# A fused attention and two-stage expert kernel: first mean and root moved into attention, the last two steps' turns and weighings placed between the first products

## The chip, the cores and the metric

One Trainium2 chip, one core of it. The metric is the time of one execution on the device in microseconds, as the median of the runs. TensorE multiplies matrices, VectorE, ScalarE and GpSimd work elementwise, SyncE issues all transfers here. TensorE writes to PSUM (8 banks), the rest lies in SBUF. In the profile PE is TensorE, DVE is VectorE, ACT is ScalarE, POOL is GpSimd, SP is SyncE.

## What is computed

Three stages, each on the output of the one before, everything in float32:

```python
# attention: 4 batches, 8 heads, 576 positions, head size 64
scores = q @ k.T / 8, masked to a window of 32 (heads 0-3)
         or to every 4th of the last 128 positions (heads 4-7)
attn = exp(scores - rowmax) / (rowsum + 1e-9);  x = attn @ v      # -> 2304 x 512
# gated layer, 512 -> 1536 -> 512
xn = x / sqrt(mean(x * x) + 1e-6) * rms_g
x = (silu(xn @ w_gate) * (xn @ w_val)) @ w_out
# 8 experts, 512 -> 1024 -> 512, weights P from 8 rounds of row and column scaling
out = sum_e P[:, e] * (relu(x @ w1[e]) @ w2[e])
```

## The kernel before

**Order.** Every engine has its own list of instructions, written out by hand; semaphores (`wait_ge`) tie them together. Nothing is planned at run time: an instruction that waits holds up all behind it on its engine.

**Attention** runs in 16 steps `t` (batch t // 4, pair of heads t % 4), as a pipeline three steps deep. For step t, TensorE makes the scores (`scores`, L692 and L696, in two halves), VectorE the row maxima (`maxima`), ScalarE the exponentials (`exps`, L994) in the following step, VectorE the row sums and their inverses (`sum_rows`), GpSimd the division (`normalise` on that engine, L501, in three thirds). Three steps later TensorE turns the result (`turn`, L711, transposes a third into bank 4 or 5), ScalarE copies it to SBUF (`copy_turned`, L1005), and TensorE weighs the rows of v with it (`weigh`, L726). VectorE writes x (`write_x`, L1341 and L1345), GpSimd squares it (`squares_of`, L513), and VectorE adds the squares of the four pairs (`add_squares_of`, L1353). `turn` waits for the division and for free banks, `weigh` for the copy and for `write_x` of the step before.

**The root.** `mean_squares(part)` (L738) sums the squares over the features by matmuls with a constant: part 0 for the first 768 tokens (12 matmul records), part 1 for the rest (24). `root(part)` on ScalarE (L1012) takes the square root, which needs another function table than the exponential. `invert_rms` (L1358) inverts it, `spread` (L752) lays it over the partitions on TensorE, and `normalise` on VectorE (L1366) multiplies x by it and by rms_g.

**Gated layer.** Tokens go in three pairs of tiles of 384, the 1536 hidden features in units of 256; unit k has a gate chain `gate1(k)` (q = 2k), a val chain `val1(k)` (q = 2k + 1), and, one unit later, the down products `down1`. A chain is a Strassen-like scheme of seven products P1, P5, U2, C11, U3, C12, C21 instead of eight. Each is six matmuls of 128x384 (L801 to L803), since every operand is split into an upper, rounded part (ScalarE) and a lower part, the difference (VectorE). The operands for x of the first pair are named in `X_FIRST = (B11, T1_, T2_, B21, T3, B22, T4)`: two are parts of x itself (B11, B21, B22) and the T ones are sums, made by GpSimd (`sum_x2`, L597 to L610) and, the second, by VectorE. `split_x2` (L1069) is the upper part, `leave_x2` (L1400) the lower one. U2 goes on from a copy of P1's result that ScalarE makes (`seed`, L1074), C12 and C21 need `copy_p5` (L1079), `copy_u2` (L1084), `sum_c22` (L1432) and `sum_c12` (L1438).

Weights are treated alike: GpSimd makes four sums of a unit (`sum_gate`, `sum_val`, L519 to L530), ScalarE the upper parts (`upper_gate`, `upper_val`, L1017; `upper_out`, L1048), VectorE the lower ones (`leave_gate`, `leave_val`, L1371; `leave_out`, L1393). For unit 0 this is done in attention, in the steps that `GATE_SUMS`, `GATE_UPPER`, `GATE_LOWER` and the like name.

**Behind attention** TensorE does: mean_squares(0), two turns of step 13, spread(0) and spread(1), the third turn, weighing of step 13, the turns of step 14; gate1(0); weighing of step 14, turns and weighing of step 15; val1(0), with mean_squares(1) ahead of U3; then gate1(1). The later units and the experts follow and are not touched.

Of the kernel before, what the change touches and what calls it, by code (L numbers as in the profile page):

```python
# [14 lines left out]
P = 128  # L15
# [4 lines left out]
PAIRS = H // 2  # L20
# [58 lines left out]
BLOCKS = ((0, 6, 0), (6, 18, 6))  # L79
# [10 lines left out]
def build(nc, qT, kT, v_win, w_gate1, w_val1, w_out1, rms_g, w_gate2, w1, w2, out):  # L90
    with ExitStack() as ctx:
# [225 lines left out]
        def _(sp):  # L317
# [68 lines left out]
            def store_last(i):  # L386
# [5 lines left out]
            load_qk(0)  # L392
            load_qk(1)
            load_v(0)
            load_v(1)
            sp.dma_start(g_col[:], rms_g.rearrange("(c p) -> p c", p=P),
                         allow_slow_non_contiguous=True).then_inc(small_loaded, 16)
            sp.dma_start(route_raw[:], w_gate2.rearrange("(c p) e -> p c e", p=P),
                         allow_slow_non_contiguous=True).then_inc(small_loaded, 16)
            for c in range(2, PAIRS):  # L400
                load_qk(c)
                load_v(c)
# [5 lines left out]
            for t in range(PAIRS, STEPS):  # L408
                if t + 3 < STEPS:
                    load_qk(t + 3)  # L410
                load_v(t)
# [34 lines left out]
        def _(pool):  # L446
# [109 lines left out]
            for t in range(STEPS + 1):  # L556
# [71 lines left out]
            for k in range(UNITS1):  # L628
# [12 lines left out]
                if k + 1 < UNITS1:  # L641
                    sum_gate(k + 1)
                    sum_val(k + 1)
                else:
                    sum_w1(0)
# [31 lines left out]
        def _(pe):  # L677
# [25 lines left out]
            def turn(t, part):  # L703
# [27 lines left out]
            def mean_squares(part):  # L731

                first, last, bank = BLOCKS[part]
                pe.wait_ge(squares_ready, (PAIRS - 1) * (B if part else 2))
                if part == 0:
                    pe.wait_ge(exp_ready, STEPS - 1)
                for j in range(first, last):
                    done = nc.tensor.matmul(ps[:, bank, j - first:j - first + 1], sumsq[:, j * P:(j + 1) * P], mean_w[:, 0:1],  # L738
                                            start=True, stop=True)
                done.then_inc(mean_ready, 1)  # L740

            def spread(t):

                if t < 2:
                    pe.wait_ge(rstd_ready, 1)
                else:
# [60 lines left out]
            def chain(q, x_slot, w_slot, seeded_bank, opening, x_waits=None):  # L807

                for n, (a, b) in enumerate(PRODUCTS, 1):
# [5 lines left out]
                    elif isinstance(q, int) and q == 1 and n == U3:  # L815
                        mean_squares(1)
# [13 lines left out]
                    product(a, b, bank, n in (P1, P5), x_slot, w_slot)  # L830

# [36 lines left out]
            for k in range(UNITS1):  # L868
                gate1(k)
                if k == 0:  # L870
                    for part in range(THIRDS):
                        weigh(STEPS - 2, part)
                    for part in range(THIRDS):
                        turn(STEPS - 1, part)
                    for part in range(THIRDS):
                        weigh(STEPS - 1, part)
                else:
# [107 lines left out]
        def _(act):  # L985
# [22 lines left out]
            def root(part):  # L1008

                first, last, bank = BLOCKS[part]  # L1010
# [708 lines left out]
```

## Time and profile before

| | |
|---|---|
| median of 3 runs | 2074.93 us (2074.74 to 2075.22) |
| the profiled execution, its own time | 2075.47 us |
| its span, first to last instruction | 2073.7 us |
| busy: TensorE, VectorE, ScalarE, GpSimd | 2021.6, 1354.4, 798.0, 617.6 us |
| mean granted clock of TensorE | 0.991 |

The profile is one execution. All positions below are microseconds from the start of the span. An idle time in brackets is what the engine waited ahead of that instruction, with the instruction that released it. Matmuls overlap, so the distance between the starts of two is their true cost, and the duration of one is longer.

### The profile page before, as it was taken

Reading aid. Unit: us, or ns where it says so; the run is one execution under the profiler, and the core shown is the slowest. Engines: PE = TensorE matmul, PEld = TensorE weight load, DVE = VectorE, ACT = ScalarE, POOL = GpSimd, SP = SyncE. Lnnn points to the kernel's source line nnn. Section 1 sums busy time; section 2 is a strip of 40 time slices with the busy share of each in tenths; the row PEclk is TensorE's granted clock in tenths of the full one; section 3 lists DMA queues with packets and bytes.
Section 4 is the critical chain, followed back from the end, with each engine's and each line's share of the span. In section 5 each row is a group of like instructions: output and inputs, shape, how many; then the busy total and the mean of one; then the engine's idle time right before and its main releaser. Section 6 shows DMA issues by size and latency. Waiting matters only on the chain.

```text
span 2073.7 us, 31124 instructions
## 1 busy us (share of the span) xinstructions
PE 2021.6 (97%) x11382; PEld 1852.2 (89%) x11382; DVE 1354.4 (65%) x2083; ACT 798.0 (38%) x1558; POOL 617.6 (30%) x597
## 2 busy tenths in 40 slices
PE   7869999999999999999999999999999999999999
PEld 5669999999989898998998998999998998998997
DVE  5947877778748655555555555555557777777776
ACT  4645545555432332332332332332334334344342
POOL 5644444444322112112112112112123333333331
PEclk9979999999999999999999999999999999999999
DMA  9501211222101101101101101101103121221221
GB/s 229 154 11 62 72 61 61 68 75 70 43 21 41 41 21 40 40 20 40 40 20 40 40 20 40 40 20 40 41 21 122 64 78 61 68 73 61 72 70 61
DMA packets 85576, 117.66 MB, mean 57 GB/s; under 512 B 5120, under 2 KB 56832, under 8 KB 85504
## 3 DMA queue, kind: packets, MB, share of 16 engines
q1 hardware_dynamic: 85504, 116.69, 17.5%
q8 instruction: 46, 0.75, 0.1%
q14 instruction: 26, 0.21, 0.0%
HBM read 111.95 MB, written 4.72 MB: 56 GB/s over the span
## 4 chain that ended last, share of the span: by engine, by line
PE 91%; DVE 4%; issue 2%; POOL 1%; DMA 1%; SPq 0%; ACT 0%; DVEq 0%; POOLq 0%; ACTq 0%
PE ps L801 15%; PE ps L803 15%; PE ps L802 15%; PE ps L791 15%; PE ps L792 15%; PE ps L790 15%; PE ps L696 1%; DVE act_lo L1459 1%; PE ps L726 0%; PE ps L711 0%; DMA w_raw<-w_gate 0%; POOL expo L501 0%; DVE x L1400 0%; DMA q_pad<-qT 0%; DVE row_max L1318 0%
## 5 line engine op out<-in xcount | busy, mean ns | idle before, releaser
L801 PE MATMUL ps<-x,w_hi 128*128 128x384 f32 x1848 | 625.7, 339 | 19.2 <-ACT ps L1074 9.9
L803 PE MATMUL ps<-x,w_lo 128*128 128x384 f32 x1848 | 622.0, 337 | 0.0
L802 PE MATMUL ps<-x,w_hi 128*128 128x384 f32 x1848 | 621.6, 336 | 0.0
L1567 DVE SCALAR_TENSOR_TENSOR acc<-ps,prob,acc 128x512 f32<-128x512 f32 x528 | 382.9, 747 | 169.1 <-PE ps L792 169.1
L790 PE MATMUL ps<-w_hi,h_hi 128*128 128x512 f32 x1152 | 449.5, 390 | 4.4 <-DVE acc L1567 4.4
L792 PE MATMUL ps<-w_hi,h_lo 128*128 128x512 f32 x1152 | 450.5, 391 | 0.0
L791 PE MATMUL ps<-w_lo,h_hi 128*128 128x512 f32 x1152 | 450.3, 391 | 0.0
L801 PEld LDWEIGHTS ps<-x,w_hi 128*128 128x128 f32 x1848 | 349.1, 189 | 31.6 <-ACT ps L1074 8.5
L1432 DVE TENSOR_TENSOR y_c<-ps,y_c 128x384 f32<-128x384 f32 x132 | 73.4, 556 | 438.9 <-PE ps L803 438.8
L1074 ACT ACTIVATE ps<-ps 128x384 f32<-128x384 f32 x132 | 62.7, 475 | 756.8 <-PE ps L803 756.8
L802 PEld LDWEIGHTS ps<-x,w_hi 128*128 128x128 f32 x1848 | 349.5, 189 | 2.5
L803 PEld LDWEIGHTS ps<-x,w_lo 128*128 128x128 f32 x1848 | 349.2, 189 | 0.0
L519 POOL TENSOR_TENSOR w_sum<-w_raw 128x256 f32<-128x256 f32 x82 | 62.3, 759 | 876.7 <-DMA w_raw<-w 809.2
L790 PEld LDWEIGHTS ps<-w_hi,h_hi 128*128 128x128 f32 x1152 | 216.7, 188 | 48.5 <-issue 3.9
L792 PEld LDWEIGHTS ps<-w_hi,h_lo 128*128 128x128 f32 x1152 | 216.5, 188 | 45.3
L791 PEld LDWEIGHTS ps<-w_lo,h_hi 128*128 128x128 f32 x1152 | 216.5, 188 | 43.2
L587 POOL TENSOR_TENSOR w_lo<-w_raw,w_hi 128x1024 fp32r<-128x1024 f32 x64 | 153.7, 2402 | 309.1 <-ACT w_hi L1152 309.1
L1480 DVE TENSOR_TENSOR w_lo<-w_raw,w_hi 128x512 fp32r<-128x512 f32 (+1 forms) x128 | 127.3, 1034 | 1.5 <-ACT w_hi L1144 1.4
L1157 ACT ACTIVATE h_hi<-ps 128x384 fp32r<-128x384 f32 x192 | 94.0, 490 | 60.3 <-PE ps L803 58.5
L1537 DVE SCALAR_TENSOR_TENSOR h_lo<-ps,h_hi 128x384 fp32r<-128x384 f32 x192 | 105.3, 548 | 0.1
L790 PE MATMUL ps<-act_hi,w_hi 128*128 128x384 f32 x288 | 96.6, 335 | 0.0
L791 PE MATMUL ps<-act_lo,w_hi 128*128 128x384 f32 x288 | 96.3, 334 | 0.0
(148 smaller groups left out, 2301.7 us busy)
## 6 DMA issues: line engine op xcount, KB each, us to landing
w_raw<-w SPq DMA_DIRECT2D x128, 512.0 KB, 4.2
w_raw<-w_gate SPq DMA_DIRECT2D x18, 512.0 KB, 4.9
val_raw<-w_val SPq DMA_DIRECT2D x18, 512.0 KB, 3.6
w_raw<-w_out SPq DMA_DIRECT2D x18, 512.0 KB, 3.8
v_t<-v_win SPq DMA_DIRECT2D x16, 432.0 KB, 6.1
k_t<-kT SPq DMA_DIRECT2D x16, 288.0 KB, 3.8
q_pad<-qT SPq DMA_DIRECT2D x32, 144.0 KB, 5.9
result<-acc SPq DMA_DIRECT2D x5, 768.0 KB, 3.9
```

The costliest lines, as they stand in the source:

```text
L587: nc.gpsimd.tensor_tensor(w2_lo[slot][:], w2_raw[:], w2_hi[slot][:].bitcast(F32), ALU.subtract).then_inc(w2_ready, 1)
L790: nc.tensor.matmul(dst, wh, xh, start=(m == 0), stop=False)
L791: nc.tensor.matmul(dst, wh, xl, start=False, stop=False)
L792: last = nc.tensor.matmul(dst, wl, xh, start=False, stop=(m == n - 1))
L801: nc.tensor.matmul(dst, hi, x_hi, start=(opens and c == 0), stop=False, skip_group_check=True)
L802: nc.tensor.matmul(dst, hi, x_lo, start=False, stop=False, skip_group_check=True)
L803: last = nc.tensor.matmul(dst, lo, x_hi, start=False, stop=(c == HALF_D - 1), skip_group_check=True)
L1157: nc.scalar.activation(h_hi[:, par, side, f, :], src, ACT.Relu).then_inc(h_hi_ready, 1)
L1432: nc.vector.tensor_tensor(y_c22[:], ps[:, bank, 0:TS], y_c22[:], ALU.add).then_inc(c22_ready, 1)
L1480: last = nc.vector.tensor_tensor(lo, raw, hi.bitcast(F32), ALU.subtract)
L1537: nc.vector.scalar_tensor_tensor(out=h_lo[:, par, side, f, :], in0=src, scalar=0.0, in1=h_hi[:, par, side, f, :].bitcast(F32), op0=ALU.max ...
L1567: nc.vector.scalar_tensor_tensor(out=o, in0=y, scalar=weight, in1=o, op0=ALU.mult, op1=ALU.add).then_inc(o_free, 1)
```

## The change

It does four things.

1. SyncE's order of loads is one loop: k and q of step t, then v of step t - 2; the two small loads behind step 1's, and the first gate, val and out weights behind those of t = 7, 9 and 11 (before: v of steps 0 and 1 ahead of k and q of step 2, the three weights together behind k and q of step 6). The sums and splits of the first weights move three to four steps on with them.
2. mean_squares(0) stands in step 14 on TensorE, ahead of the third turn of step 11, and writes beside that turn's result in bank 5. root(0) stands in ScalarE's step 14 behind the exponentials and ahead of the third copy; invert_rms(0) in VectorE's step 15.
3. The turns of step 14 and its weighing follow P5 of the first gate chain, the turns of step 15 follow C11, its weighing U3. The other engines' orders follow. w_out's first lower part is made by GpSimd behind attention. mean_squares(1) goes from the first val chain to the second gate chain, behind P5; root(1) and invert_rms(1) go with it.
4. GpSimd makes the second unit's gate sums ahead of the squares of steps 12 to 15.

```diff
-GATE_SUMS, VAL_SUMS = (4, 5), (6, 7)
-GATE_UPPER, GATE_LOWER = {5: (0,), 6: (1, 2)}, {7: (0, 1), 8: (2,)}
-VAL_UPPER, VAL_LOWER = {7: (0,), 8: (1, 2)}, {9: (0, 1), 10: (2,)}
-OUT_UPPER, OUT_LOWER = 10, 11
+GATE_SUMS, VAL_SUMS = (7, 8), (9, 10)
+GATE_UPPER, GATE_LOWER = {8: (0,), 9: (1, 2)}, {10: (0, 1), 11: (2,)}
+VAL_UPPER, VAL_LOWER = {10: (0,), 11: (1, 2)}, {12: (0, 1), 13: (2,)}
+OUT_UPPER = 14
+ROOT_AT = 14
-BLOCKS = ((0, 6, 0), (6, 18, 6))
+BLOCKS = ((0, 6, TURNED_BANKS[1], THIRD * P), (6, 18, 6, 0))
 # SyncE
-            load_qk(0)
-            load_qk(1)
-            load_v(0)
-            load_v(1)
...
-            for t in range(PAIRS, PAIRS + 3):
-                load_qk(t)
-            load_gate(0)
-            load_val(0)
-            load_out(0)
...
+            for t in range(STEPS + 2):
+                if t < STEPS:
+                    load_qk(t)
+                if t >= 2:
+                    load_v(t - 2)
...
+                elif t == 7:
+                    load_gate(0)
+                elif t == 9:
+                    load_val(0)
+                elif t == 11:
+                    load_out(0)
 # GpSimd
+            squares_of(STEPS - 5)
+            leave_out(0)
             pool.wait_ge(xn_ready, DC)
             sum_x2(0, (0,))
+            normalise(STEPS - 2)
+            sum_x2(0, (2,))
             normalise(STEPS - 1)
-            squares_of(STEPS - 4)
-            sum_x2(0, (2, 3))
-            for t in range(STEPS - 3, STEPS):
+            sum_x2(0, (3,))
+            sum_gate(1)
+            for t in range(STEPS - 4, STEPS):
                 squares_of(t)
 # TensorE
+                if (t, part) == (ROOT_AT - 3, THIRDS - 1):
+                    mean_squares(0)
...
-            mean_squares(0)
-            turn(STEPS - 3, 0)
-            turn(STEPS - 3, 1)
             spread(0)
             spread(1)
-            turn(STEPS - 3, 2)
+            for part in range(THIRDS):
+                turn(STEPS - 3, part)
             for part in range(THIRDS):
                 weigh(STEPS - 3, part)
-            for part in range(THIRDS):
-                turn(STEPS - 2, part)
+            def last_steps(n):
+                if n == P5 or n == C11:
+                    for part in range(THIRDS):
+                        turn(STEPS - 2 if n == P5 else STEPS - 1, part)
+                if n == P5 or n == U3:
+                    for part in range(THIRDS):
+                        weigh(STEPS - 2 if n == P5 else STEPS - 1, part)
...
-                    elif isinstance(q, int) and q == 1 and n == U3:
-                        mean_squares(1)
...
                     product(a, b, bank, n in (P1, P5), x_slot, w_slot)
+                    if isinstance(q, int) and q == 0:
+                        last_steps(n)
+                    elif isinstance(q, int) and q == 2 and n == P5:
+                        mean_squares(1)
 # ScalarE, attention
                 if t >= 1:
                     exps(t - 1, FIRST_BANK, TILES)
+                if t == ROOT_AT:
+                    act.wait_ge(transposed, THIRDS * (t - 2))
+                    root(0)
+                    copy_turned(t - 3, 2)
 # ScalarE, unit 0
-                    split_x2(0, X_FIRST[:2])
+                    split_x2(0, X_FIRST[:3])
                     act.wait_ge(xn_ready, 2 * DC)
+                    seed(0, GATE_BANK)
+                    split_x2(0, X_FIRST[3:4])
+                    copy_p5(0)
                     for part in range(THIRDS):
                         copy_turned(STEPS - 2, part)
-                    seed(0, GATE_BANK)
-                    split_x2(0, X_FIRST[2:4])
-                    copy_p5(0)
                     split_x2(0, X_FIRST[4:5])
                     copy_u2(0, GATE_BANK)
+                    for part in range(THIRDS):
+                        copy_turned(STEPS - 1, part)
                     split_x2(0, X_FIRST[5:])
+                if k == 1:
+                    root(1)
                 gate_silu(k, 0)
 # VectorE
+                if t == ROOT_AT + 1:
+                    invert_rms(0)
+            maxima(STEPS - 1)
+            write_x(STEPS - 4)
+            normalise(0, (0, 1))
+            normalise(1, (0, 1))
+            sum_rows(STEPS - 2)
+            normalise(1, (2, 3))
-            leave_x2(0, X_FIRST[:1])
+            leave_x2(0, X_FIRST[:2])
...
+            normalise(0, (2, 3))
+            write_x(STEPS - 3)
+            leave_x2(0, X_FIRST[2:3])
             sum_rows(STEPS - 1)
+            leave_x2(0, X_FIRST[3:5])
+            write_x(STEPS - 2)
+            leave_x2(0, X_FIRST[5:6])
+            add_squares_of(STEPS - 5)
+            leave_x2(0, X_FIRST[6:])
```

Behind these, VectorE's unit 0 has `write_x(15)`, `add_squares_of(13)`, the lower gate parts of unit 1, `add_squares_of(14)`, and at its end `add_squares_of(15)`; `invert_rms(1)` stands in unit 1 behind the first chain's sums.

## Rows read from the trace of the kernel before

**Rows 1.** The page: busy time, share of the span and instructions of TensorE.
```profile
PE 2021.6 (97%) x11382; PEld 1852.2 (89%) x11382; DVE 1354.4 (65%) x2083; ACT 798.0 (38%) x1558; POOL 617.6 (30%) x597
```

**Rows 2.** Windows: busy time (instructions), granted clock, DMA engines' share, GB/s.
```profile
5.59:21.55 15.96, 9.87 (x121) 7.31 (x121) 5.43 (x9) 4.51 (x19) 5.59 (x14) 0.79 1.02 216
21.55:45.86 24.31, 20.82 (x334) 16.11 (x332) 14.22 (x26) 15.64 (x52) 14.18 (x20) 0.93 1.03 251
45.86:90.33 44.47, 39.21 (x666) 30.18 (x664) 41.46 (x62) 30.43 (x101) 32.08 (x35) 1.00 0.61 164
...
94.42:150.95 56.53, 37.32 (x269) 33.88 (x270) 31.14 (x43) 23.62 (x46) 28.66 (x33) 0.79 0.08 26
...
150.95:243.00 92.05, 92.05 (x533) 91.54 (x533) 69.80 (x113) 46.99 (x87) 37.50 (x34) 1.00 0.18 58
```

**Rows 3.** The chain that ended last: start, duration, what.
```profile
8.47 7.91 DMA q_pad<-qT
...
22.35 9.17 DMA w_raw<-w_gate
```

**Rows 4.** TensorE in attention: start, duration, work [idle before, releaser].
```profile
16.52 0.56 PE L692 MATMUL ps<-mask,spread_b 128*128 128x480 bf16 x1 [4.75 <-DMA q_pad<-qT]
...
33.68 1.17 PE L711 MATMUL ps<-ident,expo 128*96 128x128 f32 x6 [3.34 <-POOL expo L501]
...
75.75 0.37 PE L692 MATMUL ps<-mask,spread_b 128*128 128x480 bf16 x1
...
80.46 0.37 PE L692 MATMUL ps<-mask,spread_b 128*128 128x480 bf16 x1
```

**Rows 5.** VectorE in attention, the last of the five splits.
```profile
73.11 1.69 DVE L1393 TENSOR_TENSOR w_lo<-w_raw,w_hi 128x1024 fp32r<-128x1024 f32 x1
```

**Rows 6.** TensorE between attention and the second gate chain.
```profile
98.32 1.60 PE L752 MATMUL ps<-ident,rstd 128*128 128x128 f32 x12 [1.78 <-DVE rstd L1358]
...
106.23 0.73 PE L711 MATMUL ps<-ident,expo 128*96 128x128 f32 x3 [3.98 <-ACT expo_t L1005]
106.61 0.67 PE L801 MATMUL ps<-x,w_hi 128*128 128x384 f32 x1
...
118.09 0.69 PE L801 MATMUL ps<-x,w_hi 128*128 128x384 f32 x1 [4.02 <-DVE x L1400]
...
127.89 0.45 PE L801 MATMUL ps<-x,w_hi 128*128 128x384 f32 x1
...
139.24 0.69 PE L801 MATMUL ps<-x,w_hi 128*128 128x384 f32 x1 [8.01 <-ACT ps L1074]
...
143.25 3.06 PE L738 MATMUL ps<-mean_w,sumsq 128*128 128x1 f32 x24
```

**Rows 7.** ScalarE in the same stretch.
```profile
100.80 1.28 ACT L994 ACT_TABLE_LOAD   x1
102.09 2.19 ACT L994 ACTIVATE expo<-ps,neg_max 128x96 f32<-128x96 f32 x9
104.11 0.90 ACT L1069 ACTIVATE x<-acc 128x768 fp32r<-128x768 f32 x1
...
137.75 1.06 ACT L1017 ACTIVATE w_hi<-w_sum 128x1024 fp32r<-128x1024 f32 x1 [9.65 <-POOL w_sum L530]
```

**Rows 8.** GpSimd there, and w_out's lower part further on.
```profile
101.57 1.81 POOL L597 TENSOR_TENSOR first_sum<-acc 128x768 f32<-128x768 f32 x1 [1.62 <-DVE acc L1366]
...
117.18 1.85 POOL L513 TENSOR_TENSOR square<-acc 128x576 f32<-128x576 f32 x1
...
172.11 2.40 POOL L581 TENSOR_TENSOR w_lo<-w_raw,w_hi 128x1024 fp32r<-128x1024 f32 x1 [3.38 <-ACT w_hi L1048]
```

**Rows 9.** VectorE in the same stretch.
```profile
99.30 4.29 DVE L1366 SCALAR_TENSOR_TENSOR acc<-ps,g_col,acc 128x384 f32<-128x384 f32 x8 [1.03 <-PE ps L752]
...
117.95 1.90 DVE L1400 TENSOR_TENSOR x<-acc,x 128x768 fp32r<-128x768 f32 x1
119.77 0.94 DVE L1400 TENSOR_TENSOR x<-first_sum,x 128x768 fp32r<-128x768 f32 x1
```

More of the change, by code:

```diff
@@ L390, in store_last @@
                 sp.dma_start(out_form(2, i, out[n * P:(n + 1) * P, :]), out_tile(2, i)).then_inc(stored, 16)
-            load_qk(0)
-            load_qk(1)
-            load_v(0)
-            load_v(1)
[L396 to L402, printed above, removed]
-            for t in range(PAIRS, PAIRS + 3):
-                load_qk(t)
-            load_gate(0)
-            load_val(0)
-            load_out(0)
[L408 to L411, printed above, removed]
+            for t in range(STEPS + 2):
[3 more added lines that the diff above has]
+                    load_v(t - 2)
+                if t == 1:
+                    sp.dma_start(g_col[:], rms_g.rearrange("(c p) -> p c", p=P),
+                                 allow_slow_non_contiguous=True).then_inc(small_loaded, 16)
+                    sp.dma_start(route_raw[:], w_gate2.rearrange("(c p) e -> p c e", p=P),
+                                 allow_slow_non_contiguous=True).then_inc(small_loaded, 16)
+                elif t == 7:
[4 more added lines that the diff above has]
+                    load_out(0)
             for k in range(1, UNITS1):
@@ L554, in squares_of @@
                 squares(t // PAIRS, t % PAIRS)
-            for t in range(STEPS + 1):
+            for t in range(STEPS):
                 if t >= 5:
@@ L731, in mean_squares @@
             def mean_squares(part):
-                first, last, bank = BLOCKS[part]
+                first, last, bank, col = BLOCKS[part]
                 pe.wait_ge(squares_ready, (PAIRS - 1) * (B if part else 2))
-                if part == 0:
-                    pe.wait_ge(exp_ready, STEPS - 1)
                 for j in range(first, last):
-                    done = nc.tensor.matmul(ps[:, bank, j - first:j - first + 1], sumsq[:, j * P:(j + 1) * P], mean_w[:, 0:1],
+                    done = nc.tensor.matmul(ps[:, bank, col + j - first:col + j - first + 1], sumsq[:, j * P:(j + 1) * P], mean_w[:, 0:1],
                                             start=True, stop=True)
@@ L814, in chain @@
                         open_columns(VAL_BANK)
-                    elif isinstance(q, int) and q == 1 and n == U3:
-                        mean_squares(1)
+                    elif isinstance(q, int) and q == 0 and n == P5:
+                        pe.wait_ge(exp_ready, STEPS)
                     if x_waits is not None:
@@ L869, in _ @@
                 gate1(k)
[L870 to L877, printed above, removed]
+                if k:
                     down1(k - 1)
@@ L1008, in root @@
             def root(part):
-                first, last, bank = BLOCKS[part]
+                first, last, bank, col = BLOCKS[part]
                 act.wait_ge(mean_ready, part + 1)
-                nc.scalar.activation(rstd[:, first:last], ps[:, bank, 0:last - first], ACT.Sqrt, bias=eps_rms[:, 0:1]
+                nc.scalar.activation(rstd[:, first:last], ps[:, bank, col:col + last - first], ACT.Sqrt, bias=eps_rms[:, 0:1]
                                      ).then_inc(rms_ready, 1)
@@ L1121, in _ @@
                     exps(t - 1, 0, FIRST_BANK)
-                if t >= 3:
+                if t >= 3 and t != ROOT_AT:
                     copy_turned(t - 3, 2)
@@ L1131, in _ @@
                     upper_out(0)
-            root(0)
-            for part in range(THIRDS):
-                copy_turned(STEPS - 3, part)
+            copy_turned(STEPS - 3, 0)
+            copy_turned(STEPS - 3, 1)
             exps(STEPS - 1, 0, TILES)
+            copy_turned(STEPS - 3, 2)
             def split_w1_unit(m, slot):
@@ L1211, in _ @@
                     gate_silu(k, n)
-                if k == 0:
-                    for part in range(THIRDS):
-                        copy_turned(STEPS - 1, part)
                 if k + 1 < UNITS1:
@@ L1231, in _ @@
                     upper_out(k)
-                else:
-                    root(1)
                 upper_hidden(k, (0, 1))
@@ L1406, in add_squares_of @@
                     add_squares(t // PAIRS, t % PAIRS)
-            for t in range(STEPS + 1):
+            for t in range(STEPS):
                 if t >= 1:
@@ L1420, in _ @@
                     leave_val(0, VAL_LOWER[t])
-                if t == OUT_LOWER:
-                    leave_out(0)
-            invert_rms(0)
-            for half in ((0, 1), (2, 3)):
-                for t in range(2):
-                    normalise(t, half)
+                if t == ROOT_AT + 1:
[6 more added lines that the diff above has]
+            normalise(1, (2, 3))
             def sum_c22(q, bank):
@@ L1499, in _ @@
                 if k == 0:
-                    write_x(STEPS - 2)
                     write_x(STEPS - 1)
-                    for t in range(STEPS - 3, STEPS):
-                        add_squares_of(t)
+                    add_squares_of(STEPS - 3)
+                elif k == 1:
+                    invert_rms(1)
                 if k:
```

16 lines of the change are left out of this document (9 added, 7 removed).

## The prediction

> **What bounds the kernel now.** I read the busy table first: TensorE is busy for 97% of the span, so only TensorE's idle or slowly clocked stretches can be won [rows 1]. Then the busy time by stage, cut where TensorE starts a step's scores. From 150.95 us, where the second gate product chain starts, TensorE is full at clock 1.00. All that can be won lies ahead of it: attention (to 94.42) and the stage from there to 150.95, which lasts 56.53 us, has TensorE busy for 37.32 (idle 19.21) and a mean clock of 0.79 [rows 2]. I call the end of the last attention step M, at 94.42.
>
> The chain of work then names the waits of the start: the transfer of q for step 2, issued at 8.47, lands 7.91 us later, and the load of the first gate weights takes 9.17 us and ends at 31.5, under GpSimd's sum, in front of whose program order the normalisation of step 2 stands still [rows 3]. On TensorE these are the start of step 2 at 16.52 and a gap of 3.34 us ahead of 33.68 [rows 4].
>
> In the stage behind attention TensorE's gaps are 1.78 (for the root), 3.98, 4.02 (for operands of the first chain) and 8.01 us (for a seed that ScalarE copies), with 1.4 in smaller ones [rows 2, 6]. The 8.01 is ScalarE's: it stands behind the rounding of the next gate weights, which waited 9.65 us for GpSimd's sums [rows 7]; those came after the squares of steps 13 to 15. Behind the long gaps the clock is at its lower level: the 12 matmuls from 139.24 to 143.25 take 0.33 us each [rows 6], where the 533 from 150.95 on take 92.05/533 = 0.173 [rows 2], which is 1.2 against 2.4 GHz. The stage's idle 19.2 us and, from its total, some 9 us of slow clock: 56.5 - 19.2 - 9 leaves about 28.5 of work, of which 4.4 are the two mean products.
>
> **The change, part by part. Order of the loads.** The queue of SyncE puts k and q of step 2 ahead of v of steps 0 and 1 (2 x 432 KB), and the gate weights behind k and q of step 7. In 5.59 to 21.55 us the transfers move 216 GB/s with all DMA engines busy [rows 2]. 864 KB at 216 GB/s are 4.0 us: step 2 starts near 12.5 in place of 16.5. Afterwards each step needs 576 KB of k and q and 432 KB of v, 4.7 us at that rate, and TensorE's own step is 4.71 us (75.75 to 80.46) [rows 4]: both give the same pace. Step 3 can start at 12.5 + 4.7 = 17.2, step 7 at about 36.4; before it was 45.86 [rows 2]. That is 9.4 us, of which 4 come from step 2 and the rest from the gate load's wait and the low clock behind it. The gate load is issued when the weighing in TensorE's step 4 has freed a place of v, near 27.6, and needed near 36, 8.4 us for a transfer that took 9.17 in a crowded queue: hidden, or 1 us short. Bounds: 3 us (nothing but part of step 2) to 10.
>
> **Splits of the first weights.** They move three steps on; each step with one is longer on VectorE. Before, five (the last 1.69 us [rows 5], the others alike) went with 44.47 us for the eight steps from 45.86 to 90.33 [rows 2], 6.8 over 8 x 4.71. The fifth, w_out's, goes to GpSimd behind attention, where 128x1024 costs 2.40 [rows 8], beside TensorE's wait for x. Four remain: 5.4 us, gain 1.4 (0 to 2.5).
>
> **Root inside attention.** The 12 mean matmuls cost 3.06/24 x 12 = 1.5 us of TensorE in either place, but now lie in step 14, before M: +1.4. ScalarE puts a table load of 1.28 us, the root and the copy between the two exponentials: the copy is ready about 0.3 us after TensorE wants it. The load back for the exponentials falls in step 15, beside TensorE's scores, and ends its exponentials near M. Added before M: 1.4 + 0.3 + 0.2 = 1.9 (1.4 to 4). Row: the exponentials start at 102.09, where the load from 100.80 ends [rows 7]. The Trainium skill (ScalarE: Activation LUTs, What ACT_TABLE_LOAD costs) adds a drain of about 1.38 us to each switch of set; this trace does not show one, and by the page the sum would be 2.8 us worse, an estimate of 2052, inside the forecast's own range.
>
> M is then at 94.4 - 9.4 - 1.4 + 1.9 = 85.5 (range 82 to 92).
>
> **The stage behind M.** Times from M now, durations by [rows 8, 9]: two-input VectorE operations of 128x768 take 0.94 alone and 1.90 beside GpSimd's squares of 117.18; I take 1.1 to 1.2. The root being ready, the spreads run at 0 to 1.4, and VectorE's first four normalising products (0.54 each) end at 4.4, where before they began at 4.9. GpSimd finishes step 13's division and step 11's squares, then w_out (1.5 to 3.9), and makes the first sum by 6.3 (1.81). ScalarE has copies and nine exponentials to 5.0, rounds the first operand by 6.15 and the second by 7.05; VectorE's lower parts are done at 8.6 and 9.7. So the first product starts at 8.65; before it was 106.6 - 94.4 = 12.2. The turns of step 14 follow the second product (its division on GpSimd ends at 9.0), wait there for ScalarE's copy until 13.8, and the third product starts at 15.1, the fourth at 16.2. The turns of step 15 end at 18.5, the fifth product at 19.55, weighing at 20.8; the sixth waits for VectorE's operand (21.1), the seventh for its operand and the sum before it (23.8). The val chain starts at 24.9; before it was 127.9 - 94.4 = 33.5.
>
> GpSimd now sums the next gate weights at 19.4 to 22.2, ahead of squares 12 to 15. ScalarE rounds them by 27.3, just as the second val product ends (27.85), and the seed is there at 28.3: the gap of 8.01 becomes 0.5. The second gate chain starts at 33.6. To that I add 2 us for a stretch at the lower clock, since the gaps of 2.8 us and about 2 us lie close together; the 1.78 gap of before cost no clock, the 3.98 one did [rows 6]. So 35.6 (31 to 42), against 56.5.
>
> **Behind it.** mean_squares(1) moves into the second gate chain, a further 3.06 us [rows 6] that before lay ahead of 150.95. It waits for the last squares, in VectorE's order behind the val chain's last product (35.3), and TensorE comes to it at 35.7: no wait, or 1 us. ScalarE has both root and two table loads there, so the spread within the first down products comes about 1 us late. Queued behind the mean are only TensorE's products; their seed is already made. Sum 4.
>
> **Sum.** Before, 150.95. After, 85.5 + 35.6 + 3.1 + 1.0 = 125.2. Gain 25.8 us. The profiled execution took 2075.47 (span 2073.7), the median of the runs is 2074.93, half a microsecond less; from the median it is 2049. A difference under 0.2% (4.1 us) I count as no change.
>
> **Rivals.**
> *The start gives nothing for long.* Transfers set the pace of steps 2 to 7 as before, since each step's v still has to land, and the gate load, now behind more transfers, comes late to GpSimd again. For it: all 16 DMA engines are busy to 45.86 at 216 to 251 GB/s [rows 2]. Against: before, val and out weights (1 MB, 4 us) were in front too, and they now come after step 8. The gain of 9.4 becomes 3: 2055.5, range 2053 to 2059. Chance 0.15.
> *GpSimd and VectorE hold each other up.* In the new stage GpSimd has some 19 us of work beside VectorE's twelve two-input operations of the chain. At 1.90 for each rather than 1.15 it is 9 us more: 2058 (2055 to 2062). For it, the rows of 117.18, 117.95 and 119.77 [rows 8, 9]; against, some of VectorE's operations read PSUM and not two tiles of SBUF, and much of GpSimd's work lies where VectorE waits. By the Trainium skill (SBUF — State Buffer, Who interferes with whom), an operation of VectorE with two SBUF inputs is blocked by a GpSimd one that reads SBUF, whichever comes second; the trace agrees, 1.90 against 0.94. Chance 0.15.
> *Only the waits move.* The sum of the gaps stays at 19 because each product between turns waits anew for copies or operands, and the start's gain is spent on root and table loads in attention. 2071 to 2079. For it, ScalarE's queue has turns, rounding and seeds in one order; against, each of the long gaps had one named cause that is moved away. Chance 0.03.
> *Slower.* TensorE's clock stays at its lower level in the interleaved stage and beyond it: small turns and short gaps between the products. Each 128x384 matmul at that level costs 0.33 - 0.173 = 0.157 us more. The gain of 26 is gone after 164 matmuls, and slower by over 0.2% means 190: past the 84 of the first two chains, the second gate chain's 42 and the down products' 48, into the second val chain; 2080 at 200. For it: the stage's mean clock of 0.79. Against: in attention, where turns and weighings alternate with short gaps (39.21 us busy of 44.47), it is 1.00 [rows 2]. Chance 0.03.
> *All waits hidden.* Start 10, stage 31: 2042 to 2044. Chance 0.04.
>
> **The numbers.** The forecast, 2049 with 2044 to 2055 as its own range, has 0.60. The range 2042 to 2060 takes in the rivals on its side up to their middle values. Faster by over 0.2%: 0.60 + 0.15 + 0.15 + 0.04 = 0.94. Within 0.2%: most of the third rival, 0.03. Slower: 0.03.
>
> **What would show each step.** Step 2's scores near 12.5, step 7's near 36, M near 85.5. Root's table load inside attention and a single short wait for the third copy of step 11. First product 8 to 9 us behind M, val chain near 25, second gate chain near 36, with no gap above 3 us. The seed of the first val chain not behind GpSimd. 24 mean matmuls behind the second product of the second gate chain. From there the same distances to the end as before. A gate load that lands after GpSimd wants it, VectorE's 128x768 operations near 1.9, or a gap for a copy above 3 us would make the prediction too low; a clock of 1.00 all through, too high.

## The result, and the profile after

2059.96 us (median of 4 executions, 2059.00 to 2062.44) against 2074.97: a ratio of 0.9928, interval 0.9913 to 0.9942. The kernel is 15.0 us faster; the forecast was 25.9. In a later series of rounds it stood at 0.9934 (0.9921 to 0.9948), 2061.6 us. The profiled execution is the slowest of the first four: 2062.44 us, span 2060.6. The busy table of its page:

```profile
PE 2022.6 (98%) x11382; PEld 1853.7 (90%) x11382; DVE 1357.0 (66%) x2082; ACT 798.3 (39%) x1558; POOL 620.4 (30%) x598
```

By stage, cut as in [rows 2] at the starts of steps 3, 7 and 15, at the end of attention, at the second gate chain and its first down product; the first window begins at before's 5.59, and step 0 starts at 6.08 here (busy time and instructions by engine, clock, DMA share, GB/s):

```profile
5.59:16.48 10.89, 8.34 (x121) 5.82 (x121) 6.42 (x11) 5.24 (x20) 5.59 (x14) 1.00 1.02 219
16.48:39.87 23.39, 20.75 (x332) 16.67 (x333) 12.76 (x23) 12.90 (x48) 10.29 (x15) 0.93 1.05 235
39.87:88.67 48.80, 42.27 (x678) 32.86 (x676) 40.03 (x61) 33.73 (x106) 36.40 (x41) 0.97 0.77 184
92.98:128.39 35.41, 27.45 (x234) 24.65 (x234) 29.05 (x39) 19.76 (x42) 26.66 (x28) 0.90 0.13 40
128.39:142.65 14.26, 13.42 (x68) 13.10 (x67) 8.18 (x13) 8.03 (x14) 6.46 (x7) 0.76 0.01 1
```

Step 7 starts at 39.87, before at 45.86: 6.0 us gained. But from there to step 15 it takes 48.80 us where before took 44.47. The DMA engines are busy for 0.77 of that stretch, before for 0.61. M, the end of attention, is at 93.41 - 0.43 = 92.98, and was 94.42: the whole of parts 1 and 2 brought 1.4 us. The stage from M to the second gate chain lasts 35.41 us and was 56.53: 21.1 us gained. The second gate chain with the mean in it takes 14.26 us to the first down product, and took 7.29. At that product the lead over before is 158.24 - 142.65 = 15.6 us; at the end of the span it is 13.1.

TensorE in attention (start, duration, work, idle before and releaser; compare [rows 4]):

```profile
12.21 0.38 PE L694 MATMUL ps<-mask,spread_b 128*128 128x480 bf16 x1 [0.83 <-ACT expo L999]
...
16.48 0.36 PE L694 MATMUL ps<-mask,spread_b 128*128 128x480 bf16 x1 [0.41 <-DMA q_pad<-qT]
...
27.95 0.74 PE L730 MATMUL ps<-expo_t,v_t 96*64 96x64 f32 x17
31.18 0.62 PE L730 MATMUL ps<-expo_t,v_t 96*64 96x64 f32 x7 [2.48 <-issue]
...
47.33 0.74 PE L730 MATMUL ps<-expo_t,v_t 96*64 96x64 f32 x17
50.14 0.45 PE L730 MATMUL ps<-expo_t,v_t 96*64 96x64 f32 x7 [2.07 <-issue]
```

Step 2 starts at 12.21 and step 3 at 16.48, as forecast and a little better. Then the 24 matmuls of one weighing are cut: 17 run, TensorE stands 2.48 us with "issue" as the releaser, which is to say with none, and 7 follow, in step 5. In step 8 the same happens behind the same 17, for 2.07 us. No row of data ends these gaps. The transfers between 28 and 31.2 us, by queue (packets, MB, share of 16 engines):

```profile
q1 hardware_dynamic: 267, 0.71, 99.8%
q8 instruction: 1, 0.02, 2.7%
```

One packet of the instruction queue lies in it, among loads that take 99.8% of the engines. By the packet records of the trace it runs from 28.27 to 29.68, and TensorE goes on at 31.18, 1.5 us behind its end. The packet of the second gap runs from 47.56 to 48.69, again 1.5 us ahead of the 50.14 at which TensorE goes on. Below I call such a gap a stand, and what one packet brings a block.

ScalarE, to compare with [rows 7] and for the root: the table load, root and third copy in step 14, the load back, and the rounding of the next gate weights, with no wait ahead of it, and the seed.

```profile
85.48 1.28 ACT L1017 ACT_TABLE_LOAD   x1
86.77 0.27 ACT L1017 ACTIVATE rstd<-ps,eps_rms 128x6 f32<-128x6 f32 x1
86.94 0.47 ACT L1010 ACTIVATE expo_t<-ps 96x384 f32<-96x384 f32 x1
...
89.43 1.28 ACT L999 ACT_TABLE_LOAD   x1
...
120.92 1.05 ACT L1022 ACTIVATE w_hi<-w_sum 128x1024 fp32r<-128x1024 f32 x1
122.51 0.47 ACT L1079 ACTIVATE ps<-ps 128x384 f32<-128x384 f32 x1 [0.55 <-PE ps L811]
```

TensorE behind M, to compare with [rows 6]:

```profile
93.41 1.58 PE L755 MATMUL ps<-ident,rstd 128*128 128x128 f32 x12 [0.43 <-ACT expo L999]
...
98.69 0.57 PE L730 MATMUL ps<-expo_t,v_t 96*64 96x64 f32 x12 [1.36 <-ACT expo_t L1010]
101.66 0.66 PE L809 MATMUL ps<-x,w_hi 128*128 128x384 f32 x1 [2.41 <-DVE x L1408]
...
118.39 0.41 PE L809 MATMUL ps<-x,w_hi 128*128 128x384 f32 x1 [1.83 <-DVE y_c L1442]
...
123.04 0.44 PE L809 MATMUL ps<-x,w_hi 128*128 128x384 f32 x1 [0.62 <-ACT ps L1079]
...
131.48 3.29 PE L740 MATMUL ps<-mean_w,sumsq 128*128 128x1 f32 x24 [0.84 <-DVE sumsq L1361]
134.63 0.67 PE L809 MATMUL ps<-x,w_hi 128*128 128x384 f32 x1
```

The gap of 8.01 us ahead of the seeded product is 0.62, and no gap reaches 2.5: where before has 3.98 for a copy and 4.02 for an operand, the longest of either kind are 1.36 and 2.41. All idle time of the stage is 35.41 - 27.45 = 8.0 us, and was 19.2. GpSimd's sums of the next gate weights start at 112.92, where before ScalarE waited for them until 137.75 [rows 7]; the first row here is looked at further on:

```profile
97.25 1.80 POOL L594 TENSOR_TENSOR first_sum<-acc 128x768 f32<-128x768 f32 x1
...
112.92 0.73 POOL L516 TENSOR_TENSOR w_sum<-w_raw 128x256 f32<-128x256 f32 x1
```

The clock is at its lower level behind the 24 mean matmuls, and again at three places further on in this execution:

```profile
134.63:140.50 5.87, 5.87 (x19) 5.87 (x20) 0.79 (x1) 3.51 (x5) 0.37 (x1) 0.50 0.00 0
252.00:260.00 8.00, 5.24 (x22) 4.95 (x21) 5.79 (x10) 3.10 (x6) 1.99 (x2) 0.79 0.40 132
566.00:574.00 8.00, 8.00 (x49) 7.15 (x48) 2.62 (x6) 2.64 (x5) 0.38 (x1) 0.79 0.01 4
1556.00:1564.00 8.00, 6.12 (x27) 5.83 (x26) 4.91 (x6) 2.83 (x5) 1.86 (x2) 0.79 0.20 56
```

In the same part of its span, before had one such stretch, from 580 to 588:

```profile
580.00:588.00 8.00, 8.00 (x49) 7.38 (x48) 2.69 (x7) 2.78 (x5) 0.50 (x2) 0.79 0.01 4
```

### The profile page after: what moved, and what is told of

Same layout as the page of the kernel before. It is cut to its first block, busy times and chain, and to the rows that moved or that the text cites. A ratio compares the mean times of both kernels' runs of the same rounds, so it can differ in the third digit from the quotient of the medians.

```text
span 2060.6 us, 31129 instructions
## 1 busy us (share of the span) xinstructions
PE 2022.6 (98%) x11382; PEld 1853.7 (90%) x11382; DVE 1357.0 (66%) x2082; ACT 798.3 (39%) x1558; POOL 620.4 (30%) x598
## 4 chain that ended last, share of the span: by engine, by line
PE 92%; DVE 4%; issue 2%; POOL 1%; ACT 0%; DMA 0%; SPq 0%; DVEq 0%; POOLq 0%; ACTq 0%
PE ps L809 15%; PE ps L811 15%; PE ps L810 15%; PE ps L800 15%; PE ps L799 15%; PE ps L798 15%; PE ps L698 1%; PE ps L715 1%; DVE act_lo L1469 1%; PE ps L730 1%; DVE x L1408 0%; DMA q_pad<-qT 0%; POOL expo L498 0%; DVE row_max L1326 0%; DVE acc L1585 0%
## 5 line engine op out<-in xcount | busy, mean ns | idle before, releaser
L800 PE MATMUL ps<-act_hi,w_lo 128*128 128x384 f32 x288 | 96.3, 334 | 0.0
```

The lines of the kernel that those rows point to most:

```text
L800: last = nc.tensor.matmul(dst, wl, xh, start=False, stop=(m == n - 1))
```

## Experiments

The ratio is to the kernel before of the same rounds; runs without one are a single execution. M and the stages are read from each kernel's own trace, as above.

**1. The loads alone.** The kernel before with part 1 (loads in the new order, first weights' sums and splits later; w_out's lower part on VectorE in step 15).

```diff
 # before.py
-load_qk(0); load_qk(1); load_v(0); load_v(1) ... load_gate(0); load_val(0); load_out(0) ...
+for t in range(STEPS + 2): load_qk(t); load_v(t - 2) ...
-GATE_SUMS, VAL_SUMS = (4, 5), (6, 7)
+GATE_SUMS, VAL_SUMS = (7, 8), (9, 10)
```

> The kernel before with part 1 of the change alone: the new order of loads and the first weights' sums and splits three steps later; root, turns and sums behind attention as before. Theory (code fetch): the order of loads gains what step 2 gains, about 4 us, and loses most of the rest, because TensorE now stands still in the middle of the weighing of step 2 (17 of 24 matmuls done) and again in that of step 5, 2 to 2.5 us each, each followed by a stretch at the lower clock; M (end of attention on TensorE) near 91, 3 to 4 us ahead of before's 94.4, and the time 2071, within 0.3% of before. Rival (the forecast's own term, the loss coming from the root in attention): M near 84 and the time near 2064.

2075.34 us (12 executions, 2071.3 to 2078.7), ratio 0.9997 (0.9986 to 1.0009): no gain at all. Its trace has both stands, 2.42 and 2.34 us, with 7 of 24 matmuls left behind each:

```profile
30.10 0.45 PE L722 MATMUL ps<-expo_t,v_t 96*64 96x64 f32 x7 [2.42 <-issue]
```

Step 15 starts at 87.84 and M is at 92.3, 2.1 us ahead of before, where 3 to 4 were expected. The stage behind gives that back; w_out's split, which I had put in front of the inversion of the root, may be a part of that (the wait for the root is 2.93 us here, before 1.78 [rows 6]), so this run says less of the stage than of attention.

**2. All but the loads.**

```diff
 # after.py
-for t in range(STEPS + 2): ...        # and GATE_SUMS ... OUT_UPPER as after
+load_qk(0); load_qk(1); load_v(0) ... # and GATE_SUMS ... OUT_LOWER as before
```

> The changed kernel with part 1 undone: loads and first weights in before's order, w_out's lower part on VectorE inside attention; all else as changed. Theory: the stage behind M is what gains. M is before's 94.4 plus 2 to 3 for mean and root in attention, so 97; from M to the second gate chain 35 us as in the changed kernel against 56.5; about 2063 to 2065. Rival (the stage gains only because loads and weights lie elsewhere): the stage takes over 42 us and the time is near 2072.

2062.80 us (6 executions), ratio 0.9935 (0.9918 to 0.9951), within its interval the changed kernel's. M at 95.44, the second gate chain at 130.36: 34.9 us, so the stage's gain does not depend on the loads. It also means that the new order of loads, with its stands, gave the changed kernel nothing that these times show. TensorE behind M:

```profile
95.88 1.57 PE L758 MATMUL ps<-ident,rstd 128*128 128x128 f32 x12 [0.44 <-ACT expo L1002]
...
125.02 0.44 PE L812 MATMUL ps<-x,w_hi 128*128 128x384 f32 x1 [0.62 <-ACT ps L1082]
```

From the start of step 14 to M it takes 10.35 us, before 8.97: the mean and root in attention cost 1.4. The changed kernel takes the same 10.35.

**3. A longer warm-up.** It moves everything behind it on TensorE by 16 matmul records and 16 weight loads.

```diff
-WARM_UP = 8
+WARM_UP = 16
```

> The changed kernel with 16 instead of 8 warm-up products, 16 matmul records and 16 weight loads more ahead of everything on TensorE. Theory (the stands in mid-weighing are TensorE's instruction stream, fetched in blocks of fixed size): they move to 16 matmuls earlier in the stream, so the stand of step 5 comes after 1 of the 24 matmuls of that weighing and not after 17, and so does the one of step 8. Rival (something of the data, a late copy or a slow access): both stay behind matmul 17 of 24.

2053.49 us in one execution. Neither outcome came exactly: the weighing of step 5 now has no stand within it, and the next stands are behind 3 and 2 of the 12 matmuls of a later third, 1.04 us each:

```profile
34.38 0.28 PE L730 MATMUL ps<-expo_t,v_t 96*64 96x64 f32 x3
35.70 0.50 PE L730 MATMUL ps<-expo_t,v_t 96*64 96x64 f32 x9 [1.04 <-issue]
```

From matmul 1 of step 5's weighing to the first of these places there are 126 matmul records, each with its weight load: 252 instructions. Between the two stands of the changed kernel lie three steps of 83 records, 498 instructions, twice that. So the places lie some 250 instructions apart, and which of them costs time differs. The block of the place expected here had landed at 24.85, before step 5 began (25.39); those of the two stands landed at 34.07 and 50.57, 1.6 and 1.4 us ahead of the ends of the stands. M is at 86.3.

**4. Twelve warm-up products.**

```diff
-WARM_UP = 8
+WARM_UP = 12
```

> The changed kernel with 12 warm-up products: 8 matmul records and 8 weight loads more ahead of everything on TensorE. Theory: the stands move 8 matmuls forward in the stream, so those of steps 5 and 8 come behind matmul 9 of 24, or, where the block is there by then, the next one, a block of 256 instructions on, shows. Rival (a place in the data): behind 17 of 24 as before.

2062.46 us in one execution, no better than the changed kernel. Both stands come behind matmul 9 of 24, 8 ahead of where they were, 3.0 us each:

```profile
27.85 0.50 PE L730 MATMUL ps<-expo_t,v_t 96*64 96x64 f32 x9
31.39 1.12 PE L730 MATMUL ps<-expo_t,v_t 96*64 96x64 f32 x15 [3.04 <-issue]
...
47.29 0.50 PE L730 MATMUL ps<-expo_t,v_t 96*64 96x64 f32 x9
50.81 0.68 PE L730 MATMUL ps<-expo_t,v_t 96*64 96x64 f32 x15 [3.02 <-issue]
```

**5. Smaller loads.** It leaves most of v of batches 1 to 3 unread, so its output is another.

```diff
+cols = 2 * TILES * DH if b == 0 else 2 * DH
-sp.dma_start(v_t[...], v_win[..., c, :, :] ...)
+sp.dma_start(v_t[...][:, 0:cols], v_win[..., c, :, 0:cols] ...)
```

> The changed kernel in which the v loads of batches 1 to 3 bring only the first ninth of their columns (the rest of v is left as it is from batch 0, so the output is another): from step 4 on some 380 KB less per step. Theory (the code block is late because its transfer shares 16 full DMA engines with the loads): the blocks arrive in time or nearly, no stand over 1 us in steps 5 to 8, and M is near 86, 6 to 7 us ahead of the changed kernel's 92.9. Rival (the fetch itself is slow, full DMA engines or not): both stands stay at 2 to 2.5 us and M is at 91 to 93.

2054.34 us in one execution. No weighing is cut in two by a stand; step 7 starts at 37.29 and M is at 86.8. The weighing of step 5 still takes longer than the others, 1.33 us for its 24 matmuls where others take 0.92, so a block was some 0.4 us late there. Its windows (columns as above):

```profile
26.20:36.00 9.80, 9.35 (x164) 7.47 (x164) 8.09 (x14) 6.80 (x24) 5.09 (x7) 1.00 1.04 246
36.00:60.00 24.00, 22.59 (x370) 16.94 (x366) 21.53 (x32) 17.45 (x56) 22.14 (x28) 1.00 0.61 178
```

The clock is 1.00 in both. In the first window the DMA engines are still full (1.04), and the packet of step 5's block takes 1.27 us, not much less than the 1.41 of the changed kernel; but it begins as step 5 does (26.64 and 26.65), where in the changed kernel it began 2.0 us behind (28.27 and 26.22). So it was the start of the transfer that came late; its length hardly grew. In step 8, where the share is lower, its packet begins 1.3 us ahead of the step, and in the changed kernel 2.0 behind. The first stand varies by itself: with the same instructions in attention it was 2.48, 2.07, 2.07, 0.99 and 0.73 us in five executions (the changed kernel twice, experiments 8, 6 and 7), the second 2.07, 2.55, 2.33, 2.43 and 1.71. One execution with 0.4 and none is outside both rows, and clearly so for the second only.

**6. The last adding of squares sooner.**

```diff
                 hide(k, 1)
+                if k == 0:
+                    add_squares_of(STEPS - 1)
                 sum_c12(2 * k + 1)
```

> The changed kernel with only the last adding of squares moved two VectorE operations sooner. Theory: the gap of 0.84 us ahead of the mean matmuls goes; whether the stretch at the lower clock behind them goes too tells whether that gap or the mean matmuls themselves make it: theory says the mean matmuls (one column each), so 128x384 matmuls behind them still start 0.32 us apart for some microseconds. Rival: with the gap gone they start 0.17 apart at once.

2057.49 us in one execution, whose M is at 89.9, 3.1 us ahead of the changed kernel's in front of anything that the edit touches; so the time does not say what the edit is worth. The wait directly ahead of the mean is gone, but 0.70 us of it stand one product earlier, since the sum that the second product needs is now late. The slow matmuls behind the mean stay, for a shorter time (to 135.7):

```profile
128.80 0.44 PE L809 MATMUL ps<-x,w_hi 128*128 128x384 f32 x1 [0.70 <-DVE u_c L1448]
...
129.96 2.87 PE L740 MATMUL ps<-mean_w,sumsq 128*128 128x1 f32 x24
132.69 0.67 PE L809 MATMUL ps<-x,w_hi 128*128 128x384 f32 x1
```

**7. One mean product.** It leaves out 11 of the 12 token blocks of the mean.

```diff
-for j in range(first, last):   ... mean_w[:, 0:1]
+for j in range(first, first + 1):   ... mean_w[:, 0:12]      # part 1 only
```

> The changed kernel in which mean_squares(1) is one product of 12 columns in place of 12 products of one column; it leaves out the sums of 11 of the 12 token blocks, so the roots are others. Theory: TensorE's 3 us become 0.2, and since the gap ahead stays (it grows to about 1 us at most), the clock stays at its upper level: second gate chain to down products in 8.5 to 9 us where the changed kernel took 14.3. Rival (the gap lowers the clock): the matmuls behind it still start 0.32 us apart and the stretch takes over 10.5 us.

2058.63 us in one execution (M at 91.9). The gap of 0.85 stays, the clock stays up; second gate chain to down products 8.77 us:

```profile
127.37 0.34 PE L810 MATMUL ps<-x,w_hi 128*128 128x384 f32 x1
...
130.48 0.39 PE L741 MATMUL ps<-mean_w,sumsq 128*128 128x12 f32 x2 [0.85 <-DVE sumsq L1362]
...
136.14 0.33 PE L799 MATMUL ps<-act_hi,w_hi 128*128 128x384 f32 x1
```

So the gap alone does not lower the clock. In experiment 6 the clock fell with the row and without the gap directly ahead, which points at the row of 24 one-column matmuls; the next experiment shows that the row alone does not do it either.

**8. The sums behind the squares**, part 4 mostly undone.

```diff
 # GpSimd
-sum_gate(1)
-for t in range(STEPS - 4, STEPS):
-    squares_of(t)
+for t in range(STEPS - 4, STEPS - 1):
+    squares_of(t)
+sum_gate(1)
+squares_of(STEPS - 1)
```

> The changed kernel with part 4 mostly undone: the second unit's gate sums behind the squares of steps 12 to 14 on GpSimd and ahead of step 15's only. Theory: the squares of step 14 wait for VectorE's adding of step 13, so the sums start near 122 and end near 125 in place of 117; ScalarE's rounding and the seed behind it are 5 us later, and TensorE's gap ahead of the second val chain's third product is 5 to 6 us and not 0.6, with a stretch at the lower clock behind it; second gate chain 6 to 8 us later. Rival (the sums were not on the path any more): within 1 us of the changed kernel.

2057.75 us in one execution. The gap ahead of the seeded product is 3.65 us, not 5 to 6, and the second gate chain starts 37.1 us behind M where the changed kernel took 35.4: 1.7 us later, not 6 to 8. The val chain itself starts 1.3 us sooner after M there, which gives some of it back; less of GpSimd's work falls beside VectorE's operands in this order, but that this is the reason was not tested.

```profile
124.86 0.44 PE L810 MATMUL ps<-x,w_hi 128*128 128x384 f32 x1 [3.65 <-ACT ps L1080]
...
132.43 2.84 PE L741 MATMUL ps<-mean_w,sumsq 128*128 128x1 f32 x24
135.13 0.42 PE L810 MATMUL ps<-x,w_hi 128*128 128x384 f32 x1
```

Here the row of 24 has no gap ahead of it, and no slow matmul comes behind it: the granted clock is 1.00 from 106 to 256. From the second gate chain to the first down product it takes 10.2 us where the changed kernel took 14.26, so that product comes 47.3 us behind M and not 49.7. Of the 8.01 us gap of before, the most went without the new order on GpSimd. That order brings the second gate chain 1.7 us forward, and that it makes the whole kernel faster is not shown.

**9. Timed together.** The changed kernel again, with the longer warm-up, and with the mean in thirds:

> The changed kernel once more, beside the next two on one chip. Theory: its executions differ by several us since the stands at TensorE's code blocks (behind matmul 17 of 24) take 0.7 to 2.5 us from one execution to the next: 2057 to 2063, median 2060.

> The changed kernel with 16 warm-up products, timed. Theory: 4 to 7 us below the changed kernel of the same rounds, since the stands come where the block is nearly there (1.0 to 1.5 us instead of 2 to 2.5) and the clock stays up; ratio to before 0.990. Rival (one lucky execution): within 2 us of the changed kernel.

```diff
+WARM_UP = 16
-elif q == 2 and n == P5: mean_squares(1)
+elif q == 2 and n in (P5, U2, C11): mean_squares(1, (P5, U2, C11).index(n))
+if k == 0: add_squares_of(STEPS - 1)      # VectorE, now ahead of
 sum_c22(2 * k + 1, VAL_BANK)
```

> As the one before, with the 24 mean matmuls of part 1 in three groups of 8 behind the second, third and fourth product of the second gate chain, and the last adding of squares ahead of the val chain's first sum on VectorE. Theory: no wait ahead of them and no stretch at the lower clock behind, because no run of one-column matmuls is longer than 1 us: second gate chain to down products in 10.3 to 10.8 us where the changed kernel took 14.3 and with the longer warm-up 12.7; 2 us below the kernel with the longer warm-up. Rival (root comes later by the same amount and the spread waits for it): the gain is lost again in a gap ahead of the spread.

| | median us | range | ratio to before |
|---|---|---|---|
| changed kernel | 2061.61 | 2059.17 to 2063.93 | 0.9934 (0.9921 to 0.9948) |
| warm-up 16 | 2056.15 | 2054.08 to 2059.69 | 0.9913 (0.9899 to 0.9926) |
| warm-up 16, mean in thirds, adding sooner | 2054.64 | 2052.71 to 2058.82 | 0.9900 (0.9885 to 0.9915) |

The first stand of the changed kernel is 2.07 us here and the second 2.55; M is at 94.1, with the warm-up of 16 at 88.1. In the third kernel neither gap nor slow clock is left at the mean, and the second gate chain reaches the down products (136.46) in 9.98 us:

```profile
128.56 0.95 PE L740 MATMUL ps<-mean_w,sumsq 128*128 128x1 f32 x8
...
130.49 0.95 PE L740 MATMUL ps<-mean_w,sumsq 128*128 128x1 f32 x8
...
132.42 0.95 PE L740 MATMUL ps<-mean_w,sumsq 128*128 128x1 f32 x8
...
136.46 0.34 PE L799 MATMUL ps<-act_hi,w_hi 128*128 128x384 f32 x1
```

A kernel with the warm-up of 16 and the adding of experiment 6 had, in other rounds, 2056.31 us, ratio 0.9899 (0.9883 to 0.9915):

> The changed kernel with 16 warm-up products (TensorE's code blocks lie otherwise) and the last adding of squares two VectorE operations sooner, behind the second of the val chain's four gating products. Theory: M near 86 as with the longer warm-up alone, no wait of TensorE ahead of the 24 mean matmuls, 2053 us, ratio to before 0.989 or 0.990. Rival (the longer warm-up's single run was luck of the execution): the times lie at 2059 to 2062 as the changed kernel's.

There the two longest stands were 1.56 and 1.45 us. The longer warm-up was 5.5 us faster in the same rounds, and all four runs with it lie from 2053.5 to 2056.3. The thirds are a gain in the one trace, but the 1.5 us more cannot be told from the times.

In the eleven traces with such stands (all but experiments 2 and 5), the longest stand inside a weighing of steps 5 and 6 and the longest of steps 8 and 9 end 1.3 to 1.7 us behind the end of a packet of the instruction queue, in all 22 cases.

## Why the prediction was wrong

The direction and the size of the stage behind attention were right; attention's gain and the size of the whole were not. In the profiled execution 25.8 - 13.1 = 12.7 us are missing. Term by term:

**"Order of the loads ... That is 9.4 us", the step that failed.** Steps 2 and 3 came as forecast (12.21 and 16.48 for 12.5 and 17.2). Step 7 came at 39.87, not 36.4, a gain of 6.0 and not 9.4: there are the stand of 2.48 us in step 5 and 1.7 us of slow clock behind it, less the 0.7 that step 3 was ahead. The term took it that once the load of q and the gate load are out of the way nothing else is waited for. I had priced only the loads and engines; TensorE's own instructions are also loaded, beside loads that fill the DMA engines at 1.02 to 1.05. Experiments 3 and 4 show that the stand moves with the number of instructions ahead of it, and the packets that it ends with them; experiment 5 that it shrinks or goes with lighter loads. Before, TensorE stood 3.34 us ahead of 33.68 for GpSimd [rows 4], and the block's packet ran from 31.99 to 33.09, within that wait; removing the wait exposed the block. What is late next once a wait goes was the question to ask, and it includes the instructions themselves.

**"Four remain: 5.4 us, gain 1.4".** From step 7 to step 14 it took 42.76 us, before 39.59, forecast 38.2: 4.6 more. The second stand is 2.07, and some 1.5 more went to low clock behind it. Without them (experiment 5) it takes 39.2, so by that one execution the fifth split was worth 0.4 and not 1.4.

**Root inside attention, "1.9".** 1.4 by experiment 2. The root starts at 86.77, 1.29 us after its table load does, without a drain. So the sum by the figure of the Trainium skill (ScalarE: Activation LUTs, What ACT_TABLE_LOAD costs), worse by 2.8, did not come, as the row had said.

Together: M was forecast at 85.5 and came at 92.98, 7.5 of the 12.7. With shorter stands (experiment 3) or a small one alone (5) it is at 86.3 and 86.8.

**The stage, 35.6 (35.41 measured).** The first product comes 8.68 us behind M (8.65 forecast), the seed's gap is 0.62 (0.5), and the val chain starts at 26.5. The forecast 24.9 did not hold the 2 us for a stretch at the lower clock, which I had added at the end; the stretch is there, in the first chain: 101.66 to 105.64 for twelve matmuls. From the val chain on it takes 8.9 us (8.7). That the first product hit its time to 0.03 us has luck in it: VectorE's first normalising products ended 3.7 us behind M and not 4.4, and the time won was lost again to GpSimd (see the rivals).

**"A further 3.06 us" and "1 us", mis-sized.** Second gate chain to down products took 14.26 - 7.29 = 7.0 us more, not 4.1: 3.15 for the mean, 0.84 waiting for the last squares, and 2.9 (half of 5.87) at the lower clock. The forecast had 3.06 for the mean, 1 for a wait and nothing for the clock. In before too the matmuls behind the mean were slow, from 147.3 to 150.7, and the clock had been up between them and the slow stretch behind the 8.01 gap; I had read them as the echo of that gap. What lowers the clock here stays open in part: with the row of 24 in this place it fell in nine of ten traces, for about 3 us in seven and twice that in two, and not in experiment 8; with one product (7) or with groups of 8 it did not, in one trace each. So the 2.9 us is the dearest of these cases, and 1.7 the usual one. The late spread did not occur.

**From the down products on, "the same distances to the end".** 2.5 us longer, in this execution: three stretches of 8 us at mean clock 0.79 (1.7 us each) against one. The other kernels with a shortened stage have one to three such stretches, at nearly the same places. Why a gap of the same length (2.76 us near 253 here, 2.75 near 268 in before) is followed by the lower clock in one kernel and not in the other stays open.

**The rivals.** The time lies in the range of one rival (2055 to 2062) and just above that of another (2053 to 2059), but by another mechanism than theirs. The pace of the loads was not the limit (steps 3, 4 and 5 start 5.0 and 4.7 us apart), and GpSimd summed the first gate weights at 40.91 with no wait ahead. GpSimd and VectorE did hold each other up in places. VectorE's seven lower parts of 128x768 took 1.21 us on average (1.1 to 1.2 forecast, 1.90 in the rival). And VectorE's small operation that takes 0.17 alone took 1.45, until GpSimd's sum of 97.25 was done. VectorE worked without a break from there to the operand that the first product waited for (2.41 us), and ScalarE's part of that operand was ready at 99.37 where VectorE came to it at 100.25; so up to 0.9 us of this reached TensorE, an estimate from these rows.

```profile
97.64 1.45 DVE L1339 TENSOR_SCALAR denom<-denom 128x9 f32<-128x9 f32 x1
```

The Trainium skill (SBUF — State Buffer, Who interferes with whom) counts tensor_scalar among the operations of VectorE that can take the port pair shared with GpSimd, and says that whoever issues first gets it for the whole instruction while the other fully blocks. The trace agrees, as GpSimd's 1.80 us, begun first, end at 99.05 and VectorE's operation at 99.09.

## What to carry to other kernels

A wait on a data operand can hide a wait for the engine's own instructions. Where a straight-line program of TensorE runs beside saturated transfers, look for a group of equal instructions cut in two with no releaser, count the instructions between two such cuts, look for the instruction packet ahead of each, and try shifting the program by a few cheap ones: here 8 more products gave 5.5 us, and 4 more gave nothing in one execution. And read what the clock does behind a row of narrow matmuls before pricing the row by its own time: here it cost 1.7 to 2.9 us more in nine of ten traces.

## What the runs showed of the hardware

TensorE's instructions came in packets of some 16 KB (0.75 MB in 46 packets in before's page) on a queue of their own, one for some 250 matmuls and weight loads. A block that was late made TensorE stand in the middle of equal matmuls, with no releaser, until 1.3 to 1.7 us behind the end of its packet. With the DMA engines full such stands were 0.7 to 3.0 us long, and differed between executions of one kernel (2.48 and 2.07, then 2.07 and 2.55). They may add to the spread of its times, 3.4 and 4.8 us, but before, which has none of this length, spread by 5 to 9 us in the later rounds. With some 380 KB less to load per step a block was 0.4 us late at most, in the one execution.

Twenty-four 128x1 matmuls in a row in the second gate chain were followed by the lower clock in nine traces of ten (up to 18 matmuls of 128x384 at 0.32 us each), and in one they were not; in groups of 8 they were not, in one trace.
